# Four token tiles per counting matmul in the searches of the loop, partial sums added by VectorE, and digits that carry their weight

**Profiler page.** How to read it: one execution, slowest core, us unless ns; L and a number is a source line. 1 busy time by engine, 2 the same in 40 slices (tenths; PEclk the granted TensorE clock), 3 DMA queues, 4 the chain that set the end, 5 groups by cost and what they waited for, 6 DMA issues and landing times.

```text
span 852.7 us, 17707 instructions
## 1 busy us (share of the span) xinstructions
PE 805.2 (94%) x6511; PEld 765.3 (90%) x6511; DVE 544.6 (64%) x1412; ACT 293.9 (34%) x554; POOL 129.4 (15%) x154
## 2 busy tenths in 40 slices
PE   6999999945999999999999999999999999999995
PEld 4899999832889989998999899989999999999995
DVE  7888798868767557646764676567556643653221
ACT  5455545422324321431243134213321432342221
POOL 3423433333001010210021010102010210101001
PEclk9999999955999999999999999999999999999998
DMA  7788877244213101300130032003101300320000
GB/s 135 154 174 163 177 160 158 67 126 124 63 32 101 32 25 51 115 16 8 49 114 23 0 92 71 23 19 106 38 23 49 104 18 16 102 63 24 1 1 23
DMA packets 126883, 60.54 MB, mean 71 GB/s; under 512 B 106544, under 2 KB 120112, under 8 KB 126832
## 3 DMA queue, kind: packets, MB, share of 16 engines
q1 hardware_dynamic: 124144, 51.21, 24.9%
q0 software_dynamic: 2688, 8.65, 2.8%
HBM read 50.80 MB, written 9.04 MB: 70 GB/s over the span
## 4 chain that ended last, share of the span: by engine, by line
PE 83%; DVE 8%; issue 1%; ACT 1%; DMA 1%; POOL 1%; DVEq 0%; ACTq 0%; SPq 0%; POOLq 0%
PE ps L1357 41%; PE psOut L1421 14%; PE ps L1398 8%; PE psR L1316 4%; PE psI L491 3%; PE psS L480 2%; PE psT L462 2%; PE psJ L497 2%; PE psX L522 2%; PE psE L472 1%; DVE shared L922 1%; PE psX L516 1%; PE psR L1345 1%; PE psU L507 1%; DVE prob L284 1%
## 5 line engine op out<-in xcount | busy, mean ns | idle before, releaser
L1357 PE MATMUL ps<-x_hi,Wgv 128*128 128x384 f32 x960 | 280.7, 342 | 0.7 <-DVE x_lo L1061 0.7
L1357 PE MATMUL ps<-x_lo,Wgv 128*128 128x384 f32 x576 | 193.8, 336 | 0.0
L1357 PEld LDWEIGHTS ps<-x_hi,Wgv 128*128 128x128 f32 x960 | 176.6, 188 | 1.3 <-DVE x_lo L1061 1.3
L1421 PE MATMUL psOut<-Wo,h_hi 128*128 128x320 f32 x564 | 125.1, 308 | 0.0
L1212 ACT ACTIVATE h_hi<-ps 128x384 fp32r<-128x384 f32 x96 | 47.2, 491 | 184.3 <-DVE ps L1068 184.3
L1357 PEld LDWEIGHTS ps<-x_lo,Wgv 128*128 128x128 f32 x576 | 108.3, 188 | 0.0
L1421 PEld LDWEIGHTS psOut<-Wo,h_hi 128*128 128x128 f32 x564 | 96.9, 188 | 0.0
L1398 PE MATMUL ps<-h_hi,W 128*128 128x384 f32 x320 | 93.9, 346 | 0.0
L1421 PE MATMUL psOut<-Wo,h_lo 128*128 128x320 f32 x282 | 87.1, 309 | 0.0
L1357 PE MATMUL ps<-x_hi,W 128*128 128x384 f32 x315 | 86.6, 339 | 0.0
L1068 DVE TENSOR_TENSOR ps<-results,ps 128x384 f32<-128x384 f32 x96 | 53.8, 560 | 49.6 <-PE ps L1357 46.9
(11 more groups left out here) (212 smaller groups left out, 1310.4 us busy)
## 6 DMA issues: line engine op xcount, KB each, us to landing
raw<-in_moe_w_dram SPq DMA_DIRECT2D x15, 512.0 KB, 4.4
raw<-in_moe_w_dram SPq DMA_DIRECT2D x16, 480.0 KB, 3.7
raw<-in_moe_w_dram SPq DMA_DIRECT2D x16, 256.0 KB, 3.8
q_raw<-in_q_dram SPq DMA_DIRECT2D x24, 160.0 KB, 2.7
k_raw<-in_k_dram SPq DMA_DIRECT2D x24, 160.0 KB, 3.2
v_aug<-in_v_dram SPq DMA_DIRECT2D x24, 160.0 KB, 3.4
o_raw<-in_o_gate_dram SPq DMA_DIRECT2D x24, 160.0 KB, 3.5
x_dram<-x_sb SPq DMA_DIRECT2D x24, 160.0 KB, 2.2
```

Of the source, the lines that this page charges most:

```text
L1357: ins = pe.matmul(out_ap, parts(w, cols), x[:, a, :], start=(k == 0), stop=(k == len(passes) - 1))
L1421: ins = pe.matmul(psOut[t][:, 0:DM], x[:, PS + s, cols], Wo[:, f, w, :], start=(f == 0 and n == 0), stop=(f == M2 - 1 and n == 2))
```

**Old kernel.**

| | before |
|---|---|
| median of three runs | 855.42 us (853.74 to 855.82) |
| the profiled execution: its time, and its span | 854.44 us, 852.7 us |
| TensorE matmul busy | 805.2 us (94%) |
| VectorE busy | 544.6 us (64%) |
| ScalarE, GpSimd busy | 293.9 us (34%), 129.4 us (15%) |
| TensorE matmul busy, 280 to 360 us (one expert of the loop) | 78.86 of 80 us |
| TensorE matmul busy, 170 to 200 us (round 0) | 12.62 of 30 us |

**Task.**

```python
def _moe_ref(x, w_gate, w1, w2):
    N, D = x.shape
    E = w_gate.shape[1]
    cap = N // E
    logits = x @ w_gate
    order = np.argsort(-logits.flatten())
    assigned = -np.ones(N, dtype=np.int64)
    counts = np.zeros(E, dtype=np.int64)
    for idx in order:
        tok, e = (int(idx) // E, int(idx) % E)
        if assigned[tok] >= 0 or counts[e] >= cap:
            continue
        assigned[tok] = e
        counts[e] += 1
    out = np.zeros((N, D), dtype=np.float32)
    for e in range(E):
        mask = assigned == e
        out[mask] = np.maximum(x[mask] @ w1[e], 0.0) @ w2[e]
    return out

def _moe2_ref(x, w_gate, w_val, w_out):
    return (1.0 / (1.0 + np.exp(-(x @ w_gate))) * (x @ w_val)) @ w_out
```

**Change tried.** Passes 2 to 5 of rounds 1 to 6 count four tiles per matmul: 8 matmuls instead of 24, four with 4 times 31 (or 32) result columns, four with 2 times as many. Each result holds four wanted blocks, at partitions 0, 32, 64 and 96 and at one of the four column blocks each; VectorE copies three of them to the first partitions and adds the four up before it marks. The tests come in parts of 16 and 8 tiles instead of 12 and 12. In every pass and round the spread multiplies by an identity with the weight of the digit in it, so the digit arrives shifted; the threshold's base is no longer joined with the digit ahead of the next levels but after the next tests.

```diff
-    SPREAD, CAND_SUM, CAND_BELOW = 64, 128, 192
+    SPREAD, CAND_SUM, CAND_BELOW, QUAD = 64, 128, 192, 256
+
+    FOURS = (slice(0, 16), slice(16, 24))
...
+
+    quarters = kept("quarters", [P, 3, 32], F32)
+    total = kept("total", [P, 32], F32)
     digit = kept("digit", [P, 1], I32)
+
+    weighed = kept("weighed", [P, 32, E], BF16)
...
 
+    def by_four(r, n):
+
+        return n >= 2 and not (isinstance(r, int) and r == 0)
+
...
@@ -843,8 +855,10 @@
         dve.tensor_copy(act8[:, :, :], e_rank[:, :].unsqueeze(1).to_broadcast([P, NT, E])).then_inc(act_set, 1)
         dve.memset(still_open[:, :], 1.0).then_inc(act_set, 1)
         dve.memset(pref[:, NT:, :], 0.0).then_inc(act_set, 1)
+        for n, shift in enumerate(SHIFTS):
+            dve.tensor_scalar(weighed[:, n, :], ident_bf[:, 0:E], 1.0 if n == 0 else float(2 ** shift), None, ALU.mult).then_inc(act_set, 1)
         dve.wait_ge(tabled, NPASS + 2)
-        dve.wait_ge(act_set, 3)
+        dve.wait_ge(act_set, 3 + NPASS)
...
             choose(dve, r, half, link)
-            if half == 1:
-                link(r, dve.memset(base[:, :], 0))
 
...
-            if n > 0:
+            if n == 1:
                 link(r, dve.tensor_scalar(levels, thr_tab[:, n, LEVELS[n]], base[:, 0:1], to_float[:, 0:1], ALU.bitwise_or,
                                           ALU.bitwise_xor))
+            elif n > 1:
+                link(r, dve.tensor_scalar(levels, thr_tab[:, n, LEVELS[n]], digit_of(r)[:, 0:1], base[:, 0:1], ALU.bitwise_or,
+                                          ALU.bitwise_xor))
             for half in halves:
-                ts = slice(half * NT // 2, (half + 1) * NT // 2)
-                dve.tensor_tensor(above[:, ts, LEVELS[n]], best[:, ts].unsqueeze(2).to_broadcast([P, NT // 2, w]),
-                                  levels.bitcast(F32).unsqueeze(1).to_broadcast([P, NT // 2, w]),
+                ts = FOURS[half] if by_four(r, n) else slice(half * NT // 2, (half + 1) * NT // 2)
+                nt = ts.stop - ts.start
+                dve.tensor_tensor(above[:, ts, LEVELS[n]], best[:, ts].unsqueeze(2).to_broadcast([P, nt, w]),
+                                  levels.bitcast(F32).unsqueeze(1).to_broadcast([P, nt, w]),
                                   ALU.is_ge).then_inc(above_ready, 1)
+            if n > 0:
+
+                link(r, dve.tensor_tensor(base[:, :], base[:, :], to_float[:, :] if n == 1 else digit_of(r), ALU.bitwise_xor))
+
+        def digit_of(r):
+
+            return psOut[1][:, 0:1].bitcast(I32) if isinstance(r, int) and r == 0 else digit[:, 0:1]
 
         def count_full(r, n):
 
             dve.wait_ge(count_done, r * NPASS + n + 1)
+            if by_four(r, n):
+                w = LEVELS[n].stop - LEVELS[n].start
+                for k in range(1, 4):
+                    moved = dve.tensor_copy(quarters[0:E, k - 1, 0:w], psR[32 * k:32 * k + E, QUAD + k * w:QUAD + (k + 1) * w])
+                moved.then_inc(quad_chain, 1)
+                dve.wait_ge(quad_chain, 4 * ((r - 1) * (NPASS - 2) + n - 2) + 1)
+                dve.tensor_tensor(total[0:E, 0:w], psR[0:E, QUAD:QUAD + w], quarters[0:E, 0, 0:w], ALU.add).then_inc(quad_chain, 1)
+                dve.tensor_tensor(quarters[0:E, 1, 0:w], quarters[0:E, 1, 0:w], quarters[0:E, 2, 0:w], ALU.add).then_inc(quad_chain, 1)
+                sums = 4 * ((r - 1) * (NPASS - 2) + n - 2)
+                dve.wait_ge(quad_chain, sums + 3)
+                dve.tensor_tensor(total[0:E, 0:w], total[0:E, 0:w], quarters[0:E, 1, 0:w], ALU.add).then_inc(quad_chain, 1)
+                dve.wait_ge(quad_chain, sums + 4)
+                dve.tensor_scalar(full[0:E, LEVELS[n]], total[0:E, 0:w], CAP - 0.5, None, ALU.is_ge, ALU.add,
+                                  accum_out=n_full[0:E, :]).then_inc(n_full_ready, 1)
+                return
             dve.tensor_scalar(full[:, LEVELS[n]], psR[:, LEVELS[n]], CAP - 0.5, None, ALU.is_ge, ALU.add,
                               accum_out=n_full[:, :]).then_inc(n_full_ready, 1)
...
 
         def descend(r, n):
 
             dve.wait_ge(spread_done, r * NPASS + n + 1)
-
-            found = psOut[1][:, 0:1].bitcast(I32) if isinstance(r, int) and r == 0 else digit[:, :]
+            found = digit_of(r)
             if n == NPASS - 1:
                 link(r, dve.tensor_reduce(most[:, :], psR[:, SPREAD:SPREAD + E], AX.X, ALU.max))
                 link(r, dve.tensor_scalar(found, most[:, :], -1.0, None, ALU.add))
-            else:
-                link(r, dve.tensor_reduce(found, psR[:, SPREAD:SPREAD + E], AX.X, ALU.max))
-            link(r, dve.scalar_tensor_tensor(base[:, :], found, SHIFTS[n], base[:, :], ALU.logical_shift_left,
-                                             ALU.bitwise_or))
+                return
+            link(r, dve.tensor_reduce(found, psR[:, SPREAD:SPREAD + E], AX.X, ALU.max))
             if n == 0:
-
-                link(r, dve.tensor_scalar(flip[:, 0:1], base[:, :], 31, -1, ALU.arith_shift_right, ALU.bitwise_xor))
-                link(r, dve.tensor_scalar(to_float[:, :], flip[:, 0:1], -2 ** 31, None, ALU.bitwise_or))
+                step(dve.tensor_scalar(base[:, :], found, SHIFTS[n], None, ALU.logical_shift_left))
+                link(r, dve.tensor_scalar(flip[:, 0:1], found, SHIFTS[n], 31, ALU.logical_shift_left, ALU.arith_shift_right))
+                link(r, dve.tensor_scalar(to_float[:, :], flip[:, 0:1], -1, -2 ** 31, ALU.bitwise_xor, ALU.bitwise_or))
...
         def members(r):
 
-            step(dve.tensor_tensor(theta[:, 0:1], base[:, :], to_float[:, :], ALU.bitwise_xor))
+            step(dve.tensor_tensor(theta[:, 0:1], base[:, :], digit_of(r), ALU.bitwise_xor))
...
         for half in range(2):
             choose(dve, 0, half, link, slice(NT - 1, NT))
         first_tests(dve, slice(NT - 1, NT)).then_inc(above_ready, 2)
-        link(0, dve.memset(base[:, :], 0))
         finished(dve)
         for n in range(NPASS):
...
     def tensor(pe):
         def count(r, n):
             pe.wait_ge(pref_ready, r + 3)
+            if by_four(r, n):
+                w = LEVELS[n].stop - LEVELS[n].start
+
+
+                for part, fours in enumerate(FOURS):
+                    pe.wait_ge(above_ready, 2 * (r * NPASS + n) + part + 1)
+                    k = (fours.stop - fours.start) // 4
+                    tests = above[:, fours, LEVELS[n]].rearrange("p (k j) w -> p j k w", j=4)
+                    for j in range(4):
+                        t = fours.start + j
+                        ins = pe.matmul(psR[:, QUAD:QUAD + k * w], pref_cols[:, t * E:t * E + P], tests[:, j],
+                                        start=(t == 0), stop=(t == 19))
+                ins.then_inc(count_done, 1)
+                return
...
         def spread(r, n):
             pe.wait_ge(n_full_ready, r * NPASS + n + 1)
-            pe.matmul(psR[:, SPREAD:SPREAD + E], n_full[:, 0:1].to_broadcast([P, P]), ident_bf[:, 0:E], start=True,
+            pe.matmul(psR[:, SPREAD:SPREAD + E], n_full[:, 0:1].to_broadcast([P, P]), weighed[:, n, :], start=True,
                       stop=True).then_inc(spread_done, 1)
```

More of the change, by code:

```diff
@@ L708, in experts @@
     landed = sem("landed")
+    quad_chain = sem("quad_chain")
     act_set, tabled = sem("act_set"), sem("tabled")
```

**Predicted.** TensorE's matmul time was taken to set the loop's end. Per round 1.2 us less work against 1.4 to 1.7 us more waiting gave +1 to +3 us, round 0 about -1: sum +0.9, 856.3 us, range 851.5 to 859.5.

**After the run.** Run time went up by 1.1%.

The changed kernel took 865.24 us (median of four runs, 864.31 to 865.73), the kernel before, with its runs of the same comparison, 855.0 us. The ratio is 1.0111, with a 95% interval of 1.0097 to 1.0124. The profiled execution took 864.31 us, with a span of 861.5 us.

What follows compares the result with a forecast made beforehand.

Steps and rivals of the forecast that it cites:

- TensorE's work would fall by 0.29 us per count: Passes 2 to 5 of the loop rounds: eight matmuls take about 0.33 us for 0.61 to 0.62, 7 us over 24 counts.
- The marking would grow by 0.94 us: VectorE's chain ahead of marking: three copies, two independent adds and one more add, about 0.43 + 0.31 + 0.2 us.
- Two places of a round would have no room for it: Between passes 2 and 3 tests come about 0.5 us later; pass 4's spread waits about 0.5 us; pass 5 less.
- The digits with their weight would save 0.2 us per round: One VectorE operation less ahead of the next tests, 0.2 us; in round 0, five passes without the joining, about -1 us.
- The strongest way to the other side: VectorE's additions overlap with slack at passes 3 to 5, each round keeps about 0.7 us: 850.2 us; no own chance given.

**Why the prediction was wrong.**

The main cause of the 10.2 us is VectorE's longer marking in the rounds of the loop: three copies and three additions of 8 by 31 elements ahead of it, in four passes of each of six rounds, at points where TensorE, the engine that sets the end, has nothing else to do. With these six instructions put in and nothing saved on TensorE, the kernel took 866.3 us; without them, and with the 24 matmuls per count back, 851.9 us. TensorE's clock adds about 2.3 us: with spare matmuls in the longest wait the changed kernel took 862.9 us for 865.2.

The prediction was 856.3 us, 851.5 to 859.5. Its steps:

- TensorE's work would fall by 0.29 us per count, 1.2 us per round. Nearly right for the counts: a count of passes 2 to 4 takes 0.35 to 0.37 us for 0.61 to 0.62 when nothing is late, so the saving is about 0.25 us. The prediction's own rate gives that too: 744 columns at 2.1 per ns are 0.35 us and not the 0.33 put down. But little of it is kept. Against a kernel with the same additions and 24 matmuls per count, the round is 0.46 us shorter, not 1.0. TensorE's busy time in a round fell by 0.7 us, from 79.30 to 78.59.
- The marking would grow by 0.94 us. Too small, and the first of the two terms that failed. The marking itself went from 0.20 to 1.32 us: the three copies begin 0.2 us apart and take 0.58 us, where 0.43 was put down for them. Besides, the old marking began 0.47 us after the start of the subtraction ahead of it, inside its 0.56 us, and the first copy begins 0.59 us after it. From the subtraction's start to the end of the marking it is 1.91 us for 0.67, 1.24 us more. The Trainium skill, on the page "VectorE: DVE Perf Modes" in the section "The TRN2 errata — SBUF-src ops pay a fixed extra latency per instruction", says that VectorE's operations that read SBUF pay a fixed extra cost per instruction, not a factor, so that it weighs most on small ones. The trace agrees for such small operations: an addition of 8 by 31 elements takes 0.17 to 0.18 us, and the joining of 128 by 1 elements takes 0.15.
- Two places of a round would have no room for it, ahead of the tests of pass 3 and at the spread of pass 4, and the spread of pass 5 would have a smaller wait. The places were right and their size wrong. For pass 4, the prediction has 0.5 us of waiting less the 0.3 us of the shorter count; in the trace the spread begins 2.69 us after the start of its count for 2.09, 0.6 us more. Idle time of TensorE in a round grew by 1.9 us (from 0.9 to 2.8) where 1.4 to 1.7 was forecast. With four-tile counts in passes 2 and 3 alone the cost is 0.67 us per round without the clock, in passes 4 and 5 alone 0.95 us (855.7 with the spare matmuls and 857.7 us, against 851.9 us with only the digits changed). The prediction had all places at a net 0.2 to 0.5 us per round against the kernel before; the traces give 1.2 us, and 1.75 us against the digits alone. A marking that is sized 0.3 us short at three places is 0.9 us per round, by an estimate from these figures. That is the missing 0.7 to 1.0 us per round, 4 to 6 us in the sum, and most of the error.
- TensorE's clock had no place in the sum, which is the second term that failed. The wait ahead of count 3 grew from 1.1 to 1.8 us. In the trace of the change the granted clock falls after it in one round of six, and that round is 1.57 us longer. With four-tile counts in passes 2 and 3 alone, and the same wait, it falls to 0.50 in five of six, and the kernel took 864.2 us; with seven spare matmuls in the wait, 855.7 us. The Trainium skill, on the page "TensorE: Matmul & The Clock Gate" in the section "What's actually happening", says that the clock is set by how busy the array has been, and has only a full and a half level. The runs agree: the clock is 1.00 on one side of a fall and 0.50 on the other, and with the wait filled it didn't fall.
- The digits with their weight would save 0.2 us per round, and about 1 us in round 0. The loop gave more: 0.53 us per round with only the digits changed, since a gap of 0.34 us on VectorE between marking and copy went as well as the joining. Round 0 gave less: from the start of its first count to that of its last spread it took 17.20 us for 17.63. Together the digits are worth about 3 us, and they hide part of what the additions cost.
- The strongest way to the other side, that the additions vanish in slack and leave 850.2 us, didn't come about in any pass that was tried.

In sum, six rounds at 1.2 us make 7.3 us and the clock 2.3 us, together 9.6 of the 10.2 us measured. By the medians of the runs, one thing changed at a time: the digits take off 3 us, the six instructions add 14.4, the four-tile matmuls with the uneven tests take off 3.4 with the clock held up, and the clock adds 2.3.

**What to carry to other kernels.**

A saving on the busiest engine is worth only what the next handover lets through. Follow each place where it waits for another engine, and put what the change adds to that engine's chain against the slack there, instruction by instruction, with the spacing of such small instructions in the trace and not with the length of one. A count that is 0.25 us shorter can't pay for six small VectorE instructions that take 1.1 us between the count and the next thing that needs it. And where a change makes a wait of TensorE longer, look at the granted clock right behind that wait: it can cost nearly as much as the wait itself.

**What the runs showed of the hardware.**

- A wait of TensorE of 1.8 us inside an otherwise saturated loop can be followed by the half clock for about 3 us, at 1.55 us of time each. Waits of 1.1 us (before) and 0.6 us (only the digits changed) were not followed by it in any round of the traces, nor were the six of 1.7 to 1.8 us in the kernel with the six instructions added and 24 matmuls per count. Why nearly the same wait has it in five rounds of six with four-tile counts in passes 2 and 3, and in one of six in the changed kernel, stays open.
- Seven matmuls of 512 bf16 columns whose result nobody reads, 1.69 us of TensorE, were free in a wait of 1.8 us and kept the clock at 1.00: the round of the changed kernel is 81.45 us with them and 81.44 without.
- VectorE's copies of 8 by 31 elements out of PSUM begin 0.2 us apart with no wait between them; the two additions that don't depend on each other begin 0.11 us apart.
- In round 0 the same VectorE instruction on 128 by 24 elements took 1.68 us in the trace of the change and 0.24 us in that of the kernel with only the digits changed. It lies on the chain of that one execution, and its cause wasn't looked for.
